# A fourth tile buffer, weights loaded behind the tiles, and a new order of work between attention and pass 0

### What is the reference?

```python
# q, k, v: (2, 8, 768, 64); gamma = 1 - 2 ** (-5 - head)
for t in range(S):
    state = gamma * state + outer(k[:, :, t], v[:, :, t])
    y[:, :, t] = scale * q[:, :, t] @ state
# x: (1536, 512), 8 experts, w1 (8, 512, 1024), w2 (8, 1024, 512)
logits = x @ w_gate
expert_idx = argmax(logits); gate_w = softmax(logits)[expert_idx]
for i in range(N):                 # a token's place is its rank in its expert
    e = expert_idx[i]
    if counts[e] < capacity:       # capacity 384
        disp[e, counts[e]] = x[i]; pos[i] = counts[e]; counts[e] += 1; keep[i] = True
y = relu(disp @ w1) @ w2           # per expert
out[i] = gate_w[i] * y[expert_idx[i], pos[i]] if keep[i] else 0
# dense: w_in (512, 2048), w_out (2048, 512)
h = out @ w_in;  g = h * sigmoid(h);  return g @ w_out
```

### What was edited?

`LOADS` becomes 4: the fourth tile buffer is the stage of weight unit 3, whose load waits until attention is through. Units 0 and 1 are asked for behind tiles 10 and 11. The marks have three buffers, `place_ids` runs four tiles behind in place of three, and the last tile's marks are made on VectorE (`mark_last`). The remainders of pieces 2 and 3 are made on GpSimd, that of piece 0 in halves within attention. ScalarE's casts of pieces 0 to 3 move from tiles 7 to 10 to tiles 9 to 11, and its last weighings stand behind the last `copy_lT`. `sum_up` moves ahead of pass 0, and `find_passes` and `fill_table` run together behind its first h. TensorE's queue between attention and pass 0, and at the end of the dense layers, has a new order.

```diff
 UNITS = 4
-LOADS = 3
+LOADS = 4
+MARKS = 3
+POOL_LO = 2
 LATE = 9
 HBUF = 4
 TAB = 3
...
-            tile_in = sb("tile_in", [PART, LOADS, 4, DM], on=early)
+            tile_in = sb("tile_in", [PART, LOADS - 1, 4, DM], on=early)
...
-            low_mark = sb("low_mark", [PART, 2, PART], BF16, on=early)
+            low_mark = sb("low_mark", [PART, MARKS, PART], BF16, on=early)
...
-            by_expert = sb("by_expert", [PART, 2, EXPERTS, TILES * 2], BF16, on=early)
+            by_expert = sb("by_expert", [PART, MARKS, EXPERTS, TILES * 2], BF16, on=early)
...
-        qT, kT, k_in, v_in = (tile_in[:, :, i, :] for i in range(4))
+        def loaded(t):
+
+            if t % LOADS < LOADS - 1:
+                return tile_in[:, t % LOADS, :, :]
+            return stage[:, UNITS - 1, :, :, :].rearrange("p j h d -> p (j h) d")
...
                     sp.dma_start(columns_sb[:], columns).then_inc(columns_in, 16)
                 if t >= 6:
                     store_rows(t - 6)
-                if t in (4, 6):
-                    load_unit(t // 2 - 2, experts[0, t // 2 - 2, :, :])
+                if t >= TILES - 2:
+                    load_unit(t - TILES + 2, experts[0, t - TILES + 2, :, :])
             for t in range(TILES - 6, LATE):
                 store_rows(t)
             load_unit(2, experts[0, 2, :, :])
             for t in range(LATE, TILES - 1):
                 store_rows(t)
             sp.wait_ge(rows_in[1], 16)
+            sp.wait_ge(y_done, TILES)
             load_unit(3, experts[0, 3, :, :])
             store_rows(TILES - 1)
             sp.wait_ge(table_done, 1)
...
                 if t == 0:
                     pool.wait_ge(consts_in, 16)
                     pool.wait_ge(columns_in, 16)
-                if t >= 2:
-                    pool.wait_ge(ids_done, t - 1)
+                if t >= MARKS:
+                    pool.wait_ge(ids_done, t - MARKS + 1)
                 at = pos[:, t:t + 1]
                 link(nc.gpsimd.tensor_scalar(part_of[:], at, -(PART - 1) / 2, 1 / PART, ALU.add, ALU.mult))
                 link(nc.gpsimd.tensor_scalar(rounded[:], part_of[:], ROUND, None, ALU.add))
...
                 pool.wait_ge(rows_out[i], 16 * len(range(i, LATE, 4)))
             pool.wait_ge(pick0_done, 1)
             gather_rows(token_rows[0:PART * LATE, :], pick0, last_early)
-            for t in range(LATE, TILES):
+            for t in range(LATE, TILES - 1):
                 mark_places(t)
+            for slot in range(POOL_LO, AHEAD):
+                src, ring, u = piece(slot)
+                pool.wait_ge(hi_done, slot + 1)
+                pool.wait_ge(lo_done, slot)
+                nc.gpsimd.tensor_tensor(w_lo[:, ring, :, :], src, w_hi[:, ring, :, :].bitcast(F32), ALU.subtract
+                                        ).then_inc(lo_done, 1)
             for i in range(4):
                 pool.wait_ge(rows_out[i], 16 * len(range(i, TILES, 4)))
             pool.wait_ge(class_done, 1)
...
             for t in range(TILES):
                 if t >= 1:
                     copy_lT(t - 1)
-                if t >= 2:
+                if 2 <= t < TILES - 1:
                     weigh_rows(t - 2)
                 if (t % CHUNKS) < CHUNKS - 1:
                     copy_state(t)
                 if t >= 1:
                     softmax_sum(t - 1)
-                if TILES - 1 - AHEAD <= t < TILES - 1:
-                    split_hi(t - TILES + 1 + AHEAD, 16)
+                if t >= LATE:
+                    for slot in ((0,), (1, 2), (3,))[t - LATE]:
+                        split_hi(slot, 16)
             copy_lT(TILES - 1)
+            weigh_rows(TILES - 3)
+            softmax_sum(TILES - 1)
             weigh_rows(TILES - 2)
-            softmax_sum(TILES - 1)
             weigh_rows(TILES - 1)
 
             act.wait_ge(class_done, 1)
...
                 for i in range(2):
                     if i == 1 and t >= 2:
                         read_ranks(t - 2)
+                        if t == TILES - 1:
+                            first_picks()
                     dve.wait_ge(scores_done[i], t + 1)
                     if t >= 1:
                         dve.wait_ge(y_done, t)
...
 
             def clear_state():
 
-                dve.wait_ge(ids_done, CHUNKS // 2)
+                dve.wait_ge(ids_done, CHUNKS - 4)
                 nc.vector.memset(st_ps.rearrange("p c n -> p (c n)")[:, 0:DM // 2], 0.0).then_inc(state_cleared, 1)
 
             def split_lo(slot, n):
...
                 dve.wait_ge(hi_done, n)
                 nc.vector.tensor_tensor(w_lo[:, ring, :, :], src, w_hi[:, ring, :, :].bitcast(F32), ALU.subtract
                                         ).then_inc(lo_done, 1)
+
+            def split_first(half):
+
+                dve.wait_ge(hi_done, 1)
+                last = nc.vector.tensor_tensor(w_lo[:, 0, half, :], stage[:, 0, 0, half, :],
+                                               w_hi[:, 0, half, :].bitcast(F32), ALU.subtract)
+                if half == 1:
+                    last.then_inc(lo_done, 1)
+
+            def mark_last():
+
+                t = TILES - 1
+                at = pos[:, t:t + 1]
+                dve.wait_ge(routed, TILES)
+                dve.wait_ge(ids_done, t - MARKS + 1)
+                link(nc.vector.tensor_scalar(last_part[:], at, -(PART - 1) / 2, 1 / PART, ALU.add, ALU.mult))
+                link(nc.vector.tensor_scalar(last_rounded[:], last_part[:], ROUND, None, ALU.add))
+                nc.vector.tensor_scalar(last_below[:], last_rounded[:], -ROUND, -float(PART), ALU.add, ALU.mult)
+                link(nc.vector.tensor_scalar(last_whole[:], ct[:, C_PLACE:C_PLACE + TILES], last_rounded[:, 0:1], None,
+                                             ALU.is_equal))
+                pair = ct[:, C_PAIR + 2 * t:C_PAIR + 2 * t + 2]
+                link(nc.vector.tensor_tensor(last_token_at[:], last_whole[:].unsqueeze(2).to_broadcast([PART, TILES, 2]),
+                                             pair.unsqueeze(1).to_broadcast([PART, TILES, 2]), ALU.mult))
+                nc.vector.tensor_scalar(low_mark[:, t % MARKS, :], columns_sb[:, 0:PART], last_below[:, 0:1], at,
+                                        ALU.subtract, ALU.is_equal).then_inc(last_marked, 1)
+                shape = [PART, EXPERTS, 2 * TILES]
+                nc.vector.tensor_tensor(by_expert[:, t % MARKS, :, :], onehot[:, t, :].unsqueeze(2).to_broadcast(shape),
+                                        last_token_at[:].rearrange("p a n -> p (a n)").unsqueeze(1).to_broadcast(shape),
+                                        ALU.mult).then_inc(last_marked, 1)
 
             for t in range(TILES):
                 if t >= 1:
...
                     prepare()
                 if 2 <= t < TILES - 1:
                     place_rows(t - 2)
-                if t == TILES - 1:
-                    first_picks()
                 if t >= 1:
                     choose_expert(t - 1)
+                if t >= TILES - 2:
+                    split_first(t - TILES + 2)
             scale_x(TILES - 1)
             place_rows(TILES - 3)
             read_ranks(TILES - 2)
             mark_rows(TILES - 3)
+            choose_expert(TILES - 1)
             place_rows(TILES - 2)
-            choose_expert(TILES - 1)
             mark_rows(TILES - 2)
             read_ranks(TILES - 1)
             place_rows(TILES - 1)
             mark_rows(TILES - 1)
+            mark_last()
 
             n_e = counts[:]
 
...
                 nc.vector.scalar_tensor_tensor(table[:, :, 2], d0[:], float(WIDE), vals[:, 0, :], ALU.mult, ALU.add
                                                ).then_inc(table_done, 1)
 
+            def place_passes():
+
+                find_passes()
+                fill_table()
+
             def sort_places():
 
                 tshape = [PART, TILES, EXPERTS]
...
                 return last
 
             clear_tails(up_ps)
-            split_lo(0, 1)
             split_lo(1, 2)
+            sum_up()
             split_xT(0, 0)
             split_xT(0, 1)
             fill_ids()
             dve.wait_ge(id_table_done, 1)
             dve.wait_ge(x_wt_done, TILES)
             clear_tails(acc_ps).then_inc(acc_read, 4)
-            split_lo(2, 3)
 
             def expert_pass(p, between):
                 for f in range(STEPS1):
...
                     nc.vector.scalar_tensor_tensor(h_two[:, f % HBUF, 1, 0:WIDE], up_ps[:, f % 2, 0:WIDE], 0.0,
                                                    h_two[:, f % HBUF, 0, 0:WIDE].bitcast(F32), ALU.max, ALU.subtract
                                                    ).then_inc(h_lo_done, 1)
-                    if f < STEPS1 - 1:
+                    if between and f == 1:
+                        dve.wait_ge(lo_done, AHEAD)
+                    if f < STEPS1 - 1 and not (between and f == 0):
                         split_lo(f + LO_AHEAD, STEPS1 * p + f + LO_AHEAD + 1)
                     if f == STEPS1 - 2:
```

(87 more changed lines are left out.)

### What does the profiler show before the change?

How to read it: one execution, slowest core, us unless ns; L and a number is a source line. 1 busy time by engine, 2 the same in 40 slices (tenths; PEclk the granted TensorE clock), 3 DMA queues, 4 the chain that set the end, 5 groups by cost and what they waited for, 6 DMA issues and landing times.

```text
span 536.9 us, 9300 instructions
## 1 busy us (share of the span) xinstructions
PE 509.2 (95%) x3352; PEld 444.3 (83%) x3352; DVE 305.9 (57%) x577; ACT 240.4 (45%) x431; POOL 132.0 (25%) x175
## 2 busy tenths in 40 slices
PE   5999879599999999999999999999999999999995
PEld 4877769589999999999978888888888888888874
DVE  2887777466877767868663534445353444534431
ACT  1344524365775766757743434343343434334230
POOL 3868660130421504415271000021000002000002
PEclk9999988799999999999999999999999999999998
DMA  7997640937547467475366333223322226200002
GB/s 250 347 357 248 219 147 1 354 135 274 186 152 279 183 223 243 178 267 164 151 94 89 134 117 119 79 112 127 126 106 79 78 85 222 87 0 1 1 1 78
DMA packets 15918, 81.76 MB, mean 152 GB/s; under 512 B 3365, under 2 KB 3749, under 8 KB 7440
## 3 DMA queue, kind: packets, MB, share of 16 engines
q1 hardware_dynamic: 12240, 75.02, 41.2%
q0 software_dynamic: 2832, 6.22, 3.1%
q10 hardware_dynamic: 816, 0.12, 0.2%
HBM read 76.72 MB, written 6.30 MB: 155 GB/s over the span
## 4 chain that ended last, share of the span: by engine, by line
PE 83%; DMA 5%; POOL 4%; DVE 3%; issue 3%; ACT 1%; POOLq 1%; SPq 0%; ACTq 0%; DVEq 0%
PE up_ps L1087 13%; PE up_ps L1089 13%; PE up_ps L1088 13%; PE acc_ps L1094 9%; PE acc_ps L1087 8%; PE acc_ps L1088 8%; PE acc_ps L1089 8%; PE acc_ps L1095 5%; DMA tile_in<-qkv 2%; DMA rows<-token_rows,pick 1%; PE tp_ps L1079 1%; DMA out_sb<-decay 1%; POOL v_dec L409 1%; DVE w_lo L745 1%; PE tp_ps L1025 1%
## 5 line engine op out<-in xcount | busy, mean ns | idle before, releaser
L745 DVE TENSOR_TENSOR w_lo<-stage,w_hi 128x1024 fp32r<-128x1024 f32 x112 | 140.7, 1263 | 0.0
L553 ACT CAST w_hi<-stage 128x1024 fp32r<-128x1024 f32 x112 | 115.8, 1041 | 8.0 <-DMA stage<-experts 8.0
L905 DVE TENSOR_TENSOR act_out<-up_ps,act_out 128x512 f32<-128x512 f32 x48 | 33.2, 692 | 138.6 <-ACT act_out L625 138.6
L625 ACT ACTIVATE act_out<-up_ps 128x512 f32<-128x512 f32 x48 | 28.7, 598 | 154.8 <-PE up_ps L1089 154.8
L1094 PE MATMUL acc_ps<-h_two,w_hi 128*128 128x432 f32 x256 | 83.5, 378 | 0.0
L1087 PE MATMUL up_ps<-mid_hi,w_lo 128*128 128x512 f32 x192 | 75.9, 395 | 0.3 <-DVE h_two L910 0.3
L1087 PE MATMUL acc_ps<-w_hi,h_two 128*128 128x512 f32 x192 | 75.1, 391 | 0.7 <-DVE h_two L910 0.7
L1088 PE MATMUL up_ps<-mid_lo,w_hi 128*128 128x512 f32 x192 | 75.7, 395 | 0.0
L1089 PE MATMUL up_ps<-mid_hi,w_hi 128*128 128x512 f32 x192 | 75.7, 394 | 0.0
L1088 PE MATMUL acc_ps<-w_lo,h_two 128*128 128x512 f32 x192 | 75.3, 392 | 0.0
L1089 PE MATMUL acc_ps<-w_hi,h_two 128*128 128x512 f32 x192 | 74.8, 390 | 0.0
(11 more groups left out here) (137 smaller groups left out, 766.5 us busy)
## 6 DMA issues: line engine op xcount, KB each, us to landing
stage<-experts SPq DMA_DIRECT2D x32, 1024.0 KB, 5.1
stage<-dense SPq DMA_DIRECT2D x24, 1024.0 KB, 4.9
tile_in<-qkv SPq DMA_DIRECT2D x10, 1024.0 KB, 8.2
token_rows<-x_wt SPq DMA_DIRECT2D x12, 256.0 KB, 7.4
tile_in<-qkv SPq DMA_DIRECT2D x4, 512.0 KB, 5.4
rows<-token_rows,pick POOLq DMA_INDIRECT x18, 5.4
out_sb<-decay SPq DMA_DIRECT2D x1, 256.0 KB, 5.4
sorted_ids<-token_u,compact POOLq DMA_INDIRECT x12, 11.8
```

The lines of the kernel that those rows point to most:

```text
L553: nc.scalar.copy(w_hi[:, ring, :, :], src).then_inc(hi_done, 1)
L625: nc.scalar.activation(act_out[:, g % 2, :], up_ps[:, g % 2, :], ACT.Sigmoid).then_inc(sig_done, 1)
L745: nc.vector.tensor_tensor(w_lo[:, ring, :, :], src, w_hi[:, ring, :, :].bitcast(F32), ALU.subtract).then_inc(lo_done, 1)
L905: nc.vector.tensor_tensor(act_out[:, g % 2, :], up_ps[:, g % 2, :], act_out[:, g % 2, :], ALU.mult).then_inc(silu_done, 1)
```

### How fast was the old version?

| what | before |
|---|---|
| median of 3 runs | 536.43 us (535.01 to 536.73) |
| the profiled execution's own time | 538.72 us |
| its span | 536.9 us |
| granted TensorE clock, mean over the span | 0.985 |
| TensorE busy | 509.2 us, 95% of the span |
| VectorE busy | 305.9 us, 57% |
| ScalarE busy | 240.4 us, 45% |
| GpSimd busy | 132.0 us, 25% |
| chain that ended last, by engine | PE 83%, DMA 5%, POOL 4%, DVE 3%, issue 3%, ACT 1% |

### What happened to the run time?

New time over old: 0.9874, so faster.

| what | before | changed |
|---|---|---|
| median | 536.58 us (535.01 to 539.06, 4 runs) | 529.93 us (529.57 to 530.99, 4 runs) |
| the profiled execution's own time | 538.72 us | 530.99 us |
| its span | 536.9 us | 528.7 us |
| VectorE busy | 305.9 us | 309.0 us |

The ratio to before is 0.9874, with a 95% interval of 0.9838 to 0.991: 6.65 us less by the medians.

The account below looks back on a forecast made before the run. TensorE sets the kernel's end but is fed late between attention and pass 1; 2 + 2.5 + 5 + 1.5 + 0.3 = 11.3 us saved gives 525.1 us, 8 times in 10 between 521.0 and 530.5.

Parts of the forecast that it names:

- Attention: During attention: placing ids one tile later and a fourth tile buffer remove about 2 us, TensorE's wait for GpSimd's marks included.
- Start of pass 0: Between attention and pass 0: last tile's marks on VectorE and its logits copied sooner let pass 0 start 2.5 us sooner.
- The table: In pass 0: table of passes comes about 3.3 us after the first h, 5.2 sooner; 5 us pass through.
- The time behind the gather: From the gather to pass 1's transposes: some 1.5 of 2.9 us come back with shorter idle time.
- The last step: At the last step: its new order may give 0.3 us.
- The outcome feared most: First weights land late, GpSimd's remainders hold up pass 0's third step: two stalls of 7.86 us each, giving 540 us.

### Why the forecast of 525.1 us was right in direction and range, and 4.8 us too low

**The cause of the gain.** TensorE works in order and stands before the gather of pass 1's rows, and the gather waits for the table of passes. The table is complete at 85.72 us in place of 91.84, the gather lands at 98.14 in place of 103.44, and TensorE's wait for it falls from 5.9 to 1.1 us. That the table's moment is worth this was shown by its steps alone, run in one piece behind the first h in the kernel before: 533.39 us in place of 537.78, 4.4 less.

Two things bring the table forward: its own steps, packed together, and an earlier start of pass 0. The two do not add up in the changed kernel, as the packing (`sum_up` ahead of `x_two`) holds up the start. The changed kernel with the table's steps in their old places began pass 0 at 74.49 and took 531.36 us, 6.1 less than before; the changed kernel, measured beside it, began at 78.00 and took 530.52, 6.9 less. So of the whole gain the packing adds 0.8 us, though it is worth 4.4 by itself. Where the start is not held up, the two together give 9.3 to 9.5 us (below).

**Attention, 2 us forecast.** Right in size: the last tile's `xT` starts at 62.59 in place of 64.66. The share of the cause was taken wrongly: with three tile buffers again it started at 62.25, so the fourth buffer brought nothing there. The wait of 1.7 us for GpSimd's marks is gone, which fits the later `place_ids`, but this was not tried by itself, and neither were the weights loaded behind the tiles; which of the two brought the 2 us stays open. It is also not the same in every execution: with the changed attention `xT` started between 62.25 and 62.64 in five of them and at 64.25 in one, with the old at 64.66 and 64.78.

**Start of pass 0, a further 2.5 us forecast. This is the step that failed.** The first matmul came at 79.04 in place of 80.02, only 1.0 us sooner, attention's 2 included: the term was minus 1.1, not plus 2.5. The forecast took GpSimd's last marks out of the way, rightly, and put `sum_up`, which the change sets ahead of `x_two` on VectorE, at no cost. But GpSimd now makes two remainders at that very time, of 2.4 us each, and two of `sum_up`'s additions, with both inputs in SBUF, stood behind them for 2.30 and 2.19 us; TensorE waited 4.1 us for `x_two`. With `sum_up` behind `x_two`, pass 0 started at 75.08, 4.9 us sooner than before where 4.5 were forecast, and the kernel took 528.44 us (ratio to before 0.9829); with GpSimd's remainders held until `x_two` was done it took 528.26 us (0.9824). The changed kernel itself has 0.9874 and, measured again, 0.9881; its eight runs lie between 529.57 and 530.99 us, the eight without the lock ahead of pass 0 between 527.52 and 529.39. The lock cost about 2.5 to 3 us. The two kernels without it lie 9.3 and 9.5 us below the one before. The trace of the kernel before had the lock in it, with GpSimd as the one that waits: two instructions of 0.23 and 0.19 us took 1.20 and 1.02 beside VectorE's remainders.

The Trainium skill states this in "SBUF — State Buffer", section "Who interferes with whom": a VectorE instruction with two inputs in SBUF contends with a GpSimd instruction that reads SBUF, and whichever came second waits for the whole of the other. The trace agrees: 2.30, 2.19 and 2.04 us for additions of 8 elements that take 0.16 alone, each ending with GpSimd's instruction, and 0.69 us, unchanged, for `split_xT` with one input in PSUM beside the same GpSimd work.

**The table, 5 us forecast.** Right in mechanism, a little too large. The table came 3.33 us behind the first h, as forecast at 3.3, and the gather landed 5.3 us sooner; but 1.0 of these come from the start of pass 0. From there the gather lands after 19.1 us in place of 23.4, so the term is 4.3, as the gather was under way for 8.69 us in place of 7.86. The forecast's reading of the queue before was off: between the first h and the table stood three remainders of weights and two of h, not four and three.

**The time behind the gather, 1.5 us forecast.** From the gather to the next transposes it took 22.54 in place of 24.32 us, 1.8 less. Right, and in its mechanism too: it is 22.5 us in the five traces in which TensorE waited 0.2 to 1.7 us for the gather, and 24.3 and 25.0 in the two in which it waited 5.9 and 5.8.

**The last step, 0.3 us forecast.** It was worth 1.1. Before, TensorE waited at the end of the dense layers for the last h, and its next matmul was slow; this row of its timeline has no like in the changed kernel:

```profile
521.93 0.51 PE L1087 MATMUL acc_ps<-w_hi,h_two 128*128 128x512 f32 x1 [0.73 <-DVE h_two L910]
```

From those next transposes to the end it takes 409.0 and 409.1 us in the two traces with the old order at the end, and 408.0 to 408.1 in the six with the new one; nothing else in that stretch was changed.

The sum as measured, along the spans: 1.0 up to the start of pass 0, 4.3 from there to the gather, 1.8 behind it, 1.1 at the end, 8.2 us in all; the medians are 6.65 apart, as the profiled execution before was 2.1 us over its median and the one after 1.1. The measured time lies 0.6 us inside the upper bound of the range, with one term of the wrong sign and another at a quarter of its size; that it fell inside owes something to luck. The outcome feared most, weights asked for late and two new stalls, did not come: the pieces were cast in time. Its price was misread too: 7.86 us is the time that the gather was under way, and TensorE stood only 5.9 us for it.

### What carries over to other kernels?

Work moved to an idle engine is free only if it does not lock out, at that time, an engine that the critical one waits for: write down, for each VectorE instruction beside a GpSimd one, whether its inputs lie in SBUF or PSUM, and look in the trace you have for instructions of the usual shape that take far longer than usual. Small instructions do not make a stretch short: one reduction and six additions, each under 0.2 us by itself, took 5.2 us. Where an engine stands in order before a DMA, look for what decides when that DMA is issued: here that moment was worth 4.4 us by itself, and an earlier start of 3.5 us, which brought the gather forward by only 0.9, gained nothing. And gains measured one at a time need not add up: one of 4.4 us alone was worth 0.8 beside the others.

### What did the runs show of the hardware?

Some instructions of VectorE and GpSimd exclude each other whole, and short ones suffer most: 0.16 us became 2.30 on VectorE, 0.23 became 1.20 on GpSimd. An instruction with a single input met this too: with GpSimd's remainders behind `x_two`, a TENSOR_SCALAR from SBUF to SBUF of 16 elements (`pass_e<-d`) took 1.95 us in place of 0.18. A TENSOR_REDUCE from SBUF, 0.19 us, and a TENSOR_TENSOR with one input in PSUM, 0.69 us, ran beside GpSimd at full speed.

Idle time of TensorE can cost more than itself, through the granted clock. In the changed kernel with the table's steps in their old places, TensorE stood 5.4 us before the gather; the clock was at 0.50 of full speed from 95 to 101 us, and the stretch behind the gather took 24.96 us in place of 22.55. At the start of pass 0 too: after the wait of 4.1 us the first matmuls came at the lower level of 1.2 GHz (granted clock 0.50 from 80 to 84 us), 0.21 us apart; after a wait of 0.4 us in the kernel with `sum_up` behind `x_two` they were 0.11 us apart (1.00 from 75 to 77 us). There the clock fell later, to 0.50 from 82 to 84 us, behind the wait of 2.3 us for h. The changed kernel's timeline of TensorE:

```profile
79.39 0.41 PE L1168 MATMUL up_ps<-x_two,w_hi 128*128 128x216 f32 x1
79.60 0.41 PE L1169 MATMUL up_ps<-x_two,w_hi 128*128 128x216 f32 x1
```
